# Where the scale of the keys enters the triangular solve: on its diagonal instead of behind F d, with the first loop's side work spread anew

### What does this kernel compute?

```python
def _attn_ref(q, k, v, beta):                     # 4 x 8 heads, 768 steps, head size 48
    k_n = k / (np.linalg.norm(k, axis=-1, keepdims=True) + 1e-06)
    state = np.zeros((B, H, D, D)); y = np.zeros_like(q)
    for t in range(S):
        kt, vt, bt = (k_n[:, :, t], v[:, :, t], beta[:, :, t, None])
        y[:, :, t] = np.einsum('bhd,bhde->bhe', q[:, :, t], state)
        v_old = np.einsum('bhde,bhd->bhe', state, kt)
        state = state + bt[:, :, :, None] * np.einsum('bhd,bhe->bhde', kt, vt - v_old)
    return y
# then, on y as x of 3072 x 384:
#   h = relu(x @ w_in);  x = (h * h) @ w_out                     (inner size 2048)
#   out = max(x @ w1, x @ w2, x @ w3) @ w_out2                   (inner size 768)
```

### Which lines change?

The diagonal of the matrix on which the substitution works is c instead of one, so F comes out scaled, and `take_fd` becomes a plain copy, one half on DVE and one on ACT. The eviction times c is cut to the 32 columns of the diagonal blocks; the block beside the diagonal, which X uses, is copied unscaled by ACT (`take_beside`, semaphore `beside_ready`). c is transposed (`turn_scale`) for the diagonal, and `c_swap` with its transfers goes. In the first loop the state's addition, the sums, norms and weight splits have other places, and some loads another order.

```diff
-FIRST_PLAN = Plan(9, 10, 11, 5, 13, 8, 12, 13, 15, 18, 20, 22, 25, 26, 27, 28, 30)
+FIRST_PLAN = Plan(8, 10, 11, 6, 13, 9, 12, 14, 16, 18, 20, 22, 25, 26, 27, 28, 29)
-STATE_AT, LATE_SUMS, LATE_ROOT, LATE_NORMS = 1, 2, 3, 5
+LATE_NORMS = 2
-    HIGH_AT = {1: 2, 2: 3, 4: 4, 5: 5, 8: 6, 10: 7}
+    HIGH_AT = {1: 2, 2: 3, 5: 4, 6: 5, 9: 6, 12: 7}
...
+def set_diagonal(ops, f, scale, zero):
+    flat = f[:].rearrange("p j i -> p (j i)")
+    return ops.tensor_tensor(flat[:, 0:HALF * HALF:HALF + 1], scale, zero[:, 0].broadcast_to([P, HALF]), ALU.add)
...
# SP
-            load_swapped(0)
             load_piece(0)
             sp.dma_start(rows_of[2][:], kn[2]).then_inc(s.rows_in2, 16)
             load_q(1)
-            load_swapped(1)
             load_piece(1)
+            load_v(1)
+            sp.wait_ge(s.g_done, 1)
             load_piece(2)
+            load_kn(1)
+            place_last_heads(0)
             sp.wait_ge(s.ssq_ready, 3)
             load_piece(3)
-            load_v(1)
-            load_kn(1)
-            place_last_heads(0)
...
# PE, kk
-                            out_at = bank[64 * h + HALF * b:64 * h + HALF * b + HALF, b0 + r, at:at + CH]
-                            last = nc.tensor.matmul(out_at, mine, k if b == 0 else mine.unsqueeze(1).broadcast_to([64, 2, HALF]), start=True, stop=True)
+                            out_at = bank[64 * h + HALF * b:64 * h + HALF * b + HALF, b0 + r, at:at + CH - HALF * b]
+                            last = nc.tensor.matmul(out_at, mine, k if b == 0 else mine, start=True, stop=True)
...
# DVE
-                nc.vector.tensor_tensor(d.cg[:, in_tile(c), :], squares(b0), per_square(d.c_all, c), ALU.mult).then_inc(s.cg_ready, 1)
+                nc.vector.tensor_tensor(d.cg[:, in_tile(c), 0:HALF], squares(b0)[:, :, 0:HALF],
+                                        per_square(d.c_all, c, HALF), ALU.mult).then_inc(s.cg_ready, 1)
+
+            def turn_scale(i):
+                dve.wait_ge(s.c_ready, i + 1)
+                nc.vector.transpose(d.c_turn[:, i * HALF:(i + 1) * HALF], d.c_all[:, tile_cols(i)]).then_inc(s.turn_ready, 1)
...
-                for h in range(2):
-                    part = half(1 - h)
-                    nc.vector.tensor_tensor(sw_all(h, part).rearrange("p (a u e) -> p a u e", a=2, e=HD),
-                                            thins(4, part).rearrange("p a (u e) -> p a u e", e=HD),
-                                            per_thin(d.c_swap, c, part), ALU.mult).then_inc(s.w_ready, 1)
+                part = half(1 - h)
+                nc.vector.tensor_copy(in_banks(sw_all(h, part)), thins(4, part)).then_inc(s.w_ready, 1)
...
-                if i == 0 and h == STATE_AT:
-                    take_su(1)
-                if i == 0 and h == LATE_SUMS:
-                    sums(2)
                 if i == 0 and h == LATE_NORMS:
                     norms(2)
+                    turn_scale(2)
...
+                if n == 8:
+                    turn_scale(1)
...
             scale_v(1)
+            sums(2)
             take_fd(0)
...
-            split_low(1, 0, 2)
+            split_low(1, 0, FC)
...
+            take_su(1)
             split_x(0)
-            split_low(1, 2, FC)
...
# ACT
+            def take_beside(c, b0):
+                act.wait_ge(s.cg_ready, c + 1)
+                if c >= 4:
+                    act.wait_ge(s.x_done, 2 if c < 6 else c - 1)
+                for h in range(2):
+                    part = half(h, HALF)
+                    ins = nc.scalar.activation(cg_of(c)[part, in_tile(c), HALF:CH], squares(b0, part)[:, :, HALF:CH], ACT.Copy)
+                ins.then_inc(s.beside_ready, 1)
+
+            def take_fd(c, h=1):
+                if c == 0:
+                    act.wait_ge(s.sw_zero, 1)
+                act.wait_ge(s.fd_done, c + 1)
+                part = half(1 - h)
+                nc.scalar.activation(in_banks(sw_all(h, part)), thins(4, part), ACT.Copy).then_inc(s.w_ready, 1)
...
+                if h == at.kk_even + 1 and g <= LAST:
+                    take_beside(2 * g, 6)
+                if h == at.kk_odd + 1 and g <= LAST:
+                    take_beside(2 * g + 1, 6)
+                if h == at.fd_even:
+                    take_fd(ca)
+                if h == at.fd_odd:
+                    take_fd(cb)
...
+            take_beside(0, 0)
+            take_beside(1, 2)
             take_kk(2, 4)
+            take_beside(2, 4)
             take_kk(3, 6)
+            take_beside(3, 6)
...
             take_x(1, 3)
+            take_fd(0)
             keep_left(1)
             take_g(1, 3)
+            root(2)
             split_high(1)
             first_take_y()
+            take_fd(1)
```

More of the change, by code:

```diff
@@ L79, in three_products, with clear_matrix @@
     return nc.tensor.matmul(out, lhs_hi, rhs_lo, start=False, stop=last)
-def unit_matrix(eng, ops, link_sem, at, f, zero, one):
+def clear_matrix(ops, f, zero):
     sq = [P, HALF, HALF]
+    return ops.tensor_tensor(f[:], zero.broadcast_to(sq), zero.broadcast_to(sq), ALU.add)
+def set_diagonal(ops, f, scale, zero):
     flat = f[:].rearrange("p j i -> p (j i)")
[L85 to L88, removed]
+    return ops.tensor_tensor(flat[:, 0:HALF * HALF:HALF + 1], scale, zero[:, 0].broadcast_to([P, HALF]), ALU.add)
 def substitute(eng, ops, link_sem, at, b, f, tmps, solved, aside=None):
@@ L141, in build @@
         "norm_all": ([P, CYCLES * UNITS], F32, 1), "c_all": ([P, CYCLES * UNITS], F32, 1),
-        "c_swap": ([P, CYCLES * UNITS], F32, 1), "mask": ([P, 4, CH], F32, 1)}
+        "c_turn": ([P, CYCLES * HALF], F32, 1), "mask": ([P, 4, CH], F32, 1)}
     main = allocate(nc, shared | win_t | wout_t | acts | lent | scan)
@@ L222, in build @@
             "units_ready kz_zero kd_zero kt_zero kg_zero qa_zero fz_zero nz_zero sw_zero mask_ready "
-            "qa1_zero kt23_zero rows_squared beta_in rows_in0 rows_late0 rows_in1 rows_late1 rows_in2 rows_in ssq_ready root_ready norm_link c_ready cs_in "
+            "qa1_zero kt23_zero rows_squared beta_in rows_in0 rows_late0 rows_in1 rows_late1 rows_in2 rows_in ssq_ready root_ready norm_link c_ready turn_ready "
             "kz_in kd_in kt1_in kt2_in kt3_in kg_in q_in q1_in kn_in v_in "
-            "kk_done cg_ready blocks_ready sol_link dve_link solved f1_ready fz_ready left_ready "
+            "kk_done cg_ready beside_ready blocks_ready sol_link dve_link solved f1_ready fz_ready left_ready "
             "x_done xt_ready g_done g_ready qk_done a_ready ks_done vs_ready d_ready fd_done w_ready y_done y67_done y_ready y_late su_done s_ready xq_in "
@@ L268, in unit_cols, with per_square @@
             return slice(c * PAIRS, c * PAIRS + PAIRS)
-        def per_square(t, c, part=slice(0, P)):
-            n = part.stop - part.start
-            return t[part, unit_cols(c)].unsqueeze(2).broadcast_to([n, PAIRS, CH])
+        def per_square(t, c, n):
+            return t[:, unit_cols(c)].unsqueeze(2).broadcast_to([P, PAIRS, n])
         def per_thin(t, c, part=slice(0, P)):
@@ L371, in load_v @@
                 sp.dma_start(d.v_t[:].rearrange("p (u e) -> p u e", e=HD), vn[c // 2, :, units(c), :]).then_inc(s.v_in, 16)
[L373 to L379, removed]
             def load_piece(i):
@@ L447, in _ @@
                     load_piece(6)
-                    load_swapped(2)
                     sp.wait_ge(s.x_done, 4)
@@ L467, in _ @@
                     load_kn(cb + 1)
-                    if i + 3 <= LAST:
-                        load_swapped(i + 3)
             sp.wait_ge(s.xq_in, Y67 * CYCLES)
@@ L520, in solve @@
                 pool.wait_ge(s.fz_ready, g)
-                unit_matrix(pool, nc.gpsimd, s.sol_link, at, d.sol_f, zero, one)
+                clear_matrix(nc.gpsimd, d.sol_f, zero).then_inc(s.sol_link, 1)
+                pool.wait_ge(s.sol_link, at + 1)
+                pool.wait_ge(s.turn_ready, g + 1)
+                set_diagonal(nc.gpsimd, d.sol_f, d.c_turn[:, g * HALF:(g + 1) * HALF], zero).then_inc(s.sol_link, 1)
                 pool.wait_ge(s.blocks_ready, g + 1)
@@ L544, in kk @@
                     else:
-                        pe.wait_ge(s.cg_ready, c)
+                        pe.wait_ge(s.beside_ready, c)
                 kz = kg_of[c] if c < 4 else d.kg
@@ L559, in first_qk @@
                     pe.wait_ge(s.q_in, 32)
-                    pe.wait_ge(s.cg_ready, 1)
+                    pe.wait_ge(s.beside_ready, 1)
                 else:
                     pe.wait_ge(s.q1_in, 32)
-                    pe.wait_ge(s.cg_ready, 4)
+                    pe.wait_ge(s.beside_ready, 4)
                 for p in range(PAIRS):
@@ L592, in k_s @@
                 if c > 1 and c % 2 == 0 and c + 4 <= CHUNKS:
-                    pe.wait_ge(s.cg_ready, min(c + 4, CHUNKS))
+                    pe.wait_ge(s.beside_ready, min(c + 4, CHUNKS))
                 for j in range(ROWS):
@@ L611, in x_block @@
                 pe.wait_ge(s.f1_ready, c // 2 + 1)
```

(27 more changed lines are left out.)

### What did one profiled run look like?

The page is one execution under the profiler, slowest core; times in us unless marked ns, Lnnn a source line. Parts: engine busy times, 40 slices in busy tenths (PEclk is TensorE's granted clock), DMA queues, the critical chain, the costliest instruction groups (busy, mean ns, idle before and its releaser), DMA issues.

```text
span 878.4 us, 22513 instructions
## 1 busy us (share of the span) xinstructions
PE 835.2 (95%) x9941; PEld 701.6 (80%) x9941; DVE 453.1 (52%) x677; ACT 304.4 (35%) x605; POOL 253.0 (29%) x362
## 2 busy tenths in 40 slices
PE   3587999999999999999999999999999999999998
PEld 3475778778887888788878888878989898888988
DVE  8967887756665666565544444343232332413231
ACT  6734544343344334432442345322212121211211
POOL 4288289139603960396000008210000000000000
PEclk9999999999999999999999999999999999999999
DMA  7919242224222422232112260120201101020101
GB/s 187 235 46 199 46 128 79 56 92 113 63 44 86 115 62 47 62 78 67 44 51 67 69 175 1 55 73 0 72 1 38 35 18 55 1 72 1 37 0 37
DMA packets 44081, 59.45 MB, mean 68 GB/s; under 512 B 8464, under 2 KB 28176, under 8 KB 43984
## 3 DMA queue, kind: packets, MB, share of 16 engines
q1 hardware_dynamic: 41808, 53.99, 23.3%
q10 hardware_dynamic: 2176, 4.03, 1.7%
HBM read 47.28 MB, written 9.44 MB: 65 GB/s over the span
## 4 chain that ended last, share of the span: by engine, by line
PE 89%; DVE 6%; ACT 1%; issue 1%; DMA 1%; ACTq 0%; SPq 0%; POOL 0%; DVEq 0%; POOLq 0%
PE psum L75 27%; PE psum L79 25%; PE psum L76 25%; PE psum L659 2%; PE psum L699 2%; PE psum L653 1%; PE psum L554 1%; PE psum L597 1%; PE psum L607 1%; DVE sol_f L118 1%; PE psum L580 1%; PE psum L602 1%; DMA kz_first<-in_kT 1%; DVE x_lo L1080 1%; DVE relu L112 1%
## 5 line engine op out<-in xcount | busy, mean ns | idle before, releaser
L1091 DVE TENSOR_TENSOR sq<-relu 128x512 f32<-128x512 f32 x96 | 75.8, 790 | 125.6 <-ACT relu L1298 125.2
L79 PE MATMUL psum<-x_lo,wb 128*128 128x512 f32 x324 | 126.1, 389 | 0.0
L76 PE MATMUL psum<-x_hi,wb 128*128 128x512 f32 x324 | 126.1, 389 | 0.0
L75 PE MATMUL psum<-x_hi,wb 128*128 128x512 f32 x324 | 126.0, 389 | 0.0
L75 PE MATMUL psum<-x_hi,win 128*128 128x512 f32 x288 | 115.7, 402 | 7.7 <-DVE win L900 3.1
L1298 ACT ACTIVATE relu<-psum 128x512 f32<-128x512 f32 x96 | 57.3, 597 | 188.7 <-PE psum L79 188.5
L75 PE MATMUL psum<-sq_hi,wout 128*128 128x512 f32 x288 | 115.3, 400 | 1.9 <-DVE sq_lo L1096 1.0
L79 PE MATMUL psum<-x_lo,win 128*128 128x512 f32 x288 | 113.1, 393 | 1.8 <-DVE x_lo L1080 1.6
L76 PE MATMUL psum<-x_hi,win 128*128 128x512 f32 x288 | 112.8, 392 | 0.0
L76 PE MATMUL psum<-sq_hi,wout 128*128 128x512 f32 x288 | 112.4, 390 | 0.0
L79 PE MATMUL psum<-sq_lo,wout 128*128 128x512 f32 x288 | 112.3, 390 | 0.0
(11 more groups left out here) (134 smaller groups left out, 1274.6 us busy)
## 6 DMA issues: line engine op xcount, KB each, us to landing
qa<-in_qT SPq DMA_DIRECT2D x24, 192.0 KB, 4.0
v_t<-in_vn SPq DMA_DIRECT2D x12, 384.0 KB, 3.2
nz<-in_kn SPq DMA_DIRECT2D x24, 192.0 KB, 4.6
x2T<-x SPq DMA_DIRECT2D x6, 768.0 KB, 4.2
x_raw<-x2T SPq DMA_DIRECT2D x6, 768.0 KB, 4.5
out_dram<-o_t SPq DMA_DIRECT2D x24, 192.0 KB, 1.9
kz<-in_kT SPq DMA_DIRECT2D x22, 192.0 KB, 3.7
raw_wb<-in_w SPq DMA_DIRECT2D x18, 192.0 KB, 4.5
```

Of the source, the lines that this page charges most:

```text
L75: nc.tensor.matmul(out, lhs_hi, rhs_hi, start=first, stop=False)
L76: nc.tensor.matmul(out, lhs_lo, rhs_hi, start=False, stop=False)
L79: return nc.tensor.matmul(out, lhs_hi, rhs_lo, start=False, stop=last)
L1091: nc.vector.tensor_tensor(d.sq[:], d.relu[:], d.relu[:], ALU.mult).then_inc(s.sq_ready, 1)
```

### How fast was the old version?

| | |
|---|---|
| time before, median of 3 runs | 884.62 us (883.27 to 884.9) |
| the profiled execution: its time, its span | 880.17 us, 878.4 us |
| busy share of the span: PE, DVE, ACT, POOL | 95%, 52%, 35%, 29% |
| PE busy in 40 to 60, 60 to 80, 80 to 100, 100 to 140 us | 15.29, 16.20, 15.29 of 20, 39.08 of 40 us |
| mean granted PE clock in the same stretches | 0.91, 1.00, 0.91, 1.00 |
| chain that ended last: PE, DVE, ACT, DMA, issue | 89%, 6%, 1%, 1%, 1% |
| ACT copy of a 32 x 512 block out of PSUM (f, L1186) | two in 1.20 us |
| DVE L965, `take_fd`, two halves of 64 x 768 | 1.94 us |

### What happened to the run time?

Slower: a run takes 0.78% more time than it did.

The changed kernel takes 890.8 us (median of 10 runs, 887.1 to 893.73) against 883.31 us before (10 runs, 882.08 to 886.08): the ratio is 1.0078, 95% interval 1.006 to 1.0096. It is slower by 7.5 us.

A forecast was written before the change was run, and what follows sets the result against it. TensorE was taken to bound the kernel from about 90 us on. Gains of 1.7 (opening), 4 (first loop) and 1 us (clock) sum to 6.7, cut to 6.2 for new waits; forecast 878.4 us, between 875.5 and 882.

The forecast's parts named there:

- Work moved between the other engines in the later passes costs nothing: Later passes, TensorE idle 0.7 of 180 us between 220 and 400 us: moves between other engines cost and bring almost nothing.
- The smaller steps of the opening: Ahead of the first loop: second square's eviction about 0.6 us less, transpose gives back 0.2, F d halves gain 0.5 and 0.8.
- Together about 1.7 us ahead of the first loop: Opening: the shorter eviction, the added transpose and the side-by-side halves of F d together gain about 1.7 us.
- In the first loop 4 us: Ahead of step 4: split half, state addition and sums leave VectorE's busy stretch, ending TensorE's 3.1 us wait; gain 4 us.
- If that gap goes, about 1 us of lower clock: First loop, behind the wait for win's split: matmuls need not run at the lower clock (mean 0.91); gain about 1 us.
- 0.5 us kept for new waits: Whole kernel: allowance for new waits, by which the summed gain of 6.7 us was cut to 6.2.
- The rival that the forecast named: Loops: ScalarE's raw-block copies exposed (9.6 us), inverse finds GpSimd's solve unfinished, holding VectorE; about 888 us; slower given chance 0.05.

### Why was the prediction wrong?

The main cause of the slowdown is the new table of steps for the weight splits. The last piece of w_out is now split high at step 12, and its low half stands in VectorE's program behind the work of step 13; it ran at 161.80 us, when TensorE had stood since 161.05 before the matmuls that read it. TensorE waits 2.8 us for it, then runs 165 to 169 us at a mean clock of 0.57, and step 14 takes 8.73 us instead of 4.08. With the old split steps alone put back, the changed kernel took 881.95 us instead of 890.8; with the new steps alone put into the kernel before, it took 887.1 us instead of 882.86. The second cause is the new order of the loads: with the old order alone put back, it took 885.37 us. With both put back, and all else of the change kept, it took 878.69 us, ratio 0.9951 (0.9932 to 0.997), 4.2 us faster than before. That this is the number forecast for the whole change, 878.4 us, is luck: 3.4 to 3.8 us of that gain come from the new table of steps, for which the forecast had no term. With the old table too the kernel took 882.47 us, 1.2 us less than before, with an interval that reaches one (0.9974 to 1.0006).

Point by point:

- **"Work moved between the other engines in the later passes costs nothing": right.** The changed kernel is 8.5 us late 16 steps into the first MLP and about 8 us late in its last step.
- **The smaller steps of the opening (0.6 us less for the eviction, of which a transpose takes 0.2 back; 0.5 and 0.8 us from the two halves of F d side by side): right for F d, absorbed for the eviction.** The eviction went from 1.22 to 0.69 us, the transpose takes 0.20, the halves of F d take 0.96 and 0.80 us at the same time. From the start of F d's eviction to the product that reads it the changed kernel took 1.62 and 1.21 us, before 2.09 both times. The inverse came 0.53 us earlier (its transposition starts at 37.54 instead of 38.07 us), but the product X began at 40.11 us against 40.12, because the warming matmuls ahead of it now ended only then. The state update started at 50.17 instead of 52.29 us; the rest of that lead is a shorter gap in the G product (0.77 instead of 1.61 us) and matmuls behind it at the higher clock.
- **"Together about 1.7 us ahead of the first loop": not seen in the profile, and not settled by it.** In the profiled execution the first relu came 4.0 us late. The state update, started earlier, stood still for 2.36 us after 11 of 64 matmuls, with no engine to wait for; from 52 to 63 us TensorE then had a mean clock of 0.53, where it had been 1.00 before, and three products of 1.1 us took 1.9 to 2.0 us each. The sum took time off VectorE's steps and supposed that TensorE could follow. Sending the weights elsewhere moved the gap with them, so it goes with the transfers. But the first relu also came 4.5 us late in the kernel before with later splits alone, whose opening is untouched, so one profile does not charge the 4.0 us to the change.
- **"In the first loop 4 us": right up to step 4, and mostly lost behind it.** From the first relu to that of step 4 the changed kernel takes 17.70 us, before 22.26: 4.6 us. With old splits and loads it is 18.24 us. With the old step table as well it is 17.55 us, and there TensorE waited longer at step 4, for keys, and at step 15, for the low part of x, so that 1.8 us of the lead were left at step 16. The forecast carried the whole gain through to the end.
- **"If that gap goes, about 1 us of lower clock": wrong with the loads of the change.** The wait for win went, but the keys of the sixth chunk, issued behind weight pieces 3 to 6, came 7.1 us after their issue; TensorE waited 2.1 us and ran 97 to 101 us at a mean clock of 0.58. With the old order of the loads alone, that wait was gone; over all the changed kernels it is 2.1 to 3.6 us with the new order and 0 to 1.6 us with the old one.
- **The step that failed most: the moves in the first loop were entered as gains only, with 0.5 us kept for new waits.** The forecast looked at the slots that splits and loads left, and at none where they arrived. The table gave it away: piece 7 moved from step 10 to 12, and its low half runs one step later, while its reader runs at step 14. In the kernel before the split ended 9.3 us ahead of its reader. Against the relu of step 14 it now started 12.2 us later (0.7 us behind it instead of 11.5 us ahead), and that took all of the slack. Its high half was ready at 156.03 us; VectorE came to the low half only behind the other work of step 13, sums of 1.74 us last. The price was in the profile: a 3 us wait for a split, with slower matmuls behind it, was the very thing the forecast meant to remove.
- **The rival that the forecast named (ScalarE's copies exposed, the solve unfinished, 888 us) came near the time by luck: the time was lost in another way.** All of ScalarE's copies stay in the kernel with old splits and loads, which is faster than the one before.

What the runs leave open: the medians with and without late splits differ by 8.9 us in the changed kernel and by 4.2 us in the kernel before, and step 14 shows 4.7 and 4.9 us. Of the difference, 1.6 us stand at step 6 of the changed kernel, where ScalarE's half of a late split holds up relu and TensorE waits 1.3 us for it; in the kernel before the same delay cost nothing. The rest was not traced. How the 5.4 us of the loads divide between the opening and the wait for the keys stays open too, because first relus in the same opening code lie 4.5 us apart.

On the clock, the Trainium skill, "TensorE: Matmul & The Clock Gate", in its terms, puts the penalty of throttled time at that time times the share of the clock that is withheld. The trace agrees: 4.0 us at a mean of 0.57 lose 1.7 us, and with the wait of 2.8 us that is 4.5 of the 4.65 us by which step 14 grew. The page also says, in "What's actually happening", that the gate is set by how busy the engine has been recently; each low stretch listed above came behind 2.1 to 2.8 us of idle TensorE, though one such idle time in the kernel before was followed by the full clock.

### What carries over to other kernels?

A piece of work that is moved off a busy stretch has to be checked against the step that reads it: add up what else its engine has to do between its new place and its reader. A slack of 9.3 us looked large here, and a move by two steps used it up. A bundle of moves is best timed apart: here the bundle without two of its moves was 4 us faster than the kernel before, and those two cost three times as much. Where TensorE is the limit, a wait costs its own length and can cost slower matmuls behind it.

### What did the runs show of the hardware?

TensorE can stop in the middle of a string of small matmuls with no engine to wait for. The cause argued here, not measured directly, is that it runs out of instructions. The page of the changed kernel lists a queue for instructions:

```profile
q8 instruction: 78, 1.28, 0.6%
```

That is 1.28 MB in 78 packets, about 16 KB each, over the same transfer engines as the data. In the trace's records a packet of it started at 49.98 us, when the transfer engines had been full with piece 2 for 2 us, and took 1.56 us, and the state update went on at 52.99; in the kernel before, one at 50.12 us took 0.96 us with the transfer engines nearly idle. Between 42 and 64 us the eight traces have thirteen gaps of this kind, of 0.2 to 3.7 us, and each ended 1.2 to 1.5 us after such a packet had landed. Ahead of the packets of the seven longest, 1.6 to 3.7 us, the transfer engines had been busy with weights for about 2 us (shares of 0.88 to 1.05). The Trainium skill, "Runtime: NRT & Kernel Launch", section "Instruction fetch mechanics", says that instructions come in blocks of 16 KiB over the sequencer's own DMA queue, which the size of the packets bears out, and that crossing a block is mostly hidden; if these gaps are such crossings, it is not hidden here, with 64 matmuls in 1 to 2 us, and the measurement decides.

Not expected either: the same opening code had its first relu at 70.47 us in one execution and at 74.96 in another, with the lower clock at different places; in the kernel before and in the same kernel with later splits it was 71.15 and 75.68. So parts of the opening can be judged by medians only.
